# Softmax probabilities scaled on GpSimd before their transpose, instead of attention outputs scaled after it

## The diff under test

GpSimd multiplies the exponentials of each pair in place by the pair's inverse sums, and the transpose of a pair waits for that (`s_share`). VectorE inverts the sums pair by pair, after the bias of the pair that follows. The transposes of the inverse row, its copy and the division are gone; ScalarE and VectorE take `xT_hi` and `xT_lo` straight from the sums' bank. The copies of transposed pairs out of their banks are two on VectorE and two on ScalarE for a tile, where they were three and one.

```diff
@@ GpSimd
-                        if i >= 2:
-                            second_rows(n - 2, i % 2)
...
-                        pool.wait_ge(s_inv, n * 2 + 2)
-                        pool.wait_ge(s_iturn, n + 1)
-                        pool.tensor_tensor(
-                            out=inv_row[:, :, :],
...
-                            op=ALU.mult).then_inc(s_irow, 1)
+                        blocks = slice(0, 2) if i else slice(0, 1)
+                        for hp in range(HP):
+                            pool.wait_ge(s_inv, b * (2 * QT * HP) + 2 * (i * HP + hp + 1))
+                            exps = score[:, 2 * hp:2 * hp + 2, blocks, :].rearrange("p a s n -> p a (s n)")
+                            pool.tensor_tensor(
+                                out=exps, in0=exps,
+                                in1=sum_inv[:, hp, :].rearrange("p (h a) -> p h a", a=1)
+                                .to_broadcast([P, 2, (blocks.stop - blocks.start) * P]),
+                                op=ALU.mult).then_inc(s_share, 1)
@@ ScalarE
-                            if i and h == 1:
-                                take_last(n - 1, i - 1)
+                            if i and h in (1, 3):
+                                take(n - 1, i - 1, 2 + h // 2)
...
-                                take_inverse(n - 2, inverse_bank(0))
...
-                            if i >= 2 and h == H - 1:
-                                first_rows(n - 2, i % 2)
+                            if i and h == H - 1:
+                                first_rows(n - 1, sums_bank(i - 1))
@@ VectorE
-            def divide(n, slot):
...
+            def invert_pair(pair):
+
+                n, hp = divmod(pair, HP)
+                dve.wait_ge(s_exp, pair * 2 + 2)
+                nc.vector.tensor_scalar(sum_eps[:, hp, :], exp_sum[:, n % 2, 2 * hp:2 * hp + 2], EPS, None, ALU.add)\
+                    .then_inc(s_inv, 1)
+                dve.wait_ge(s_inv, pair * 2 + 1)
+                if n:
+                    dve.wait_ge(s_share, pair - HP + 1)
+                nc.vector.reciprocal(sum_inv[:, hp, :], sum_eps[:, hp, :]).then_inc(s_inv, 1)
...
-                    if j >= 0 and hp == 2:
...
-                        invert_sums(n, n % 2)
-                    if j >= 0 and hp < HP - 1:
+                    if j >= 0 and hp < 2:
                         take(n, n % QT, hp)
                     if j + AHEAD < TT * HP:
                         ahead, pair = divmod(j + AHEAD, HP)
                         biased(ahead, ahead % QT, 2 * pair)
                         biased(ahead, ahead % QT, 2 * pair + 1)
+                    if 0 <= j + 2 < TT * HP:
+                        invert_pair(j + 2)
                     if j >= HP and hp == HP - 1:
-                        divide(n - 1, (n - 1) % 2)
-                last_rows(TT - 2, 0)
-                divide(TT - 1, 1)
+                        second_rows(n - 1)
+                second_rows(TT - 1)
                 copy_logits(0)
-                last_rows(TT - 1, 1)
@@ TensorE
                     def turn(i, hp):
 
                         n = b * QT + i
-                        pe.wait_ge(s_exp, n * H + (2 * hp + 2))
+                        pe.wait_ge(s_share, n * HP + (hp + 1))
...
-                    def turn_inverse(n, dst):
...
                         if j:
                             outputs((j - 1) // HP, (j - 1) % HP)
-                        if hp == 1:
-                            pe.wait_ge(s_tt, (b * QT + i) * H + (H + 8))
-                        if i and hp == 1:
-                            turn_inverse(b * QT + i - 1, inverse_bank(0))
...
-                turn_inverse(TT - 1, inverse_bank(TT - 1))
```

More of the change, by code:

```diff
@@ L97, in attention_moe_ffn @@
         x_row = sb(att, "x_row", [P, 2, HD])
-        inv_row = sb(att, "inv_row", [P, H, D])
-        inv_col = sb(att, "inv_col", [P, HD])
         neg_max = sb(att, "neg_max", [P, 2, H])
@@ L107, in attention_moe_ffn @@
         score = sb(band, "score", [P, H, 2, P])
+        sum_eps = sb(band, "sum_eps", [P, HP, 2])
+        sum_inv = sb(band, "sum_inv", [P, HP, 2])
         probT = sb(band, "probT", [P, 2, 2, 2, P])
@@ L181, in attention_moe_ffn @@
         s_xn = sem("s_xn")
[L182 to L186, removed]
+        s_share = sem("s_share")
         s_xt = sem("s_xt")
@@ L279, in sums_bank @@
             return bank[6 + n % 2]
-        def inverse_bank(n):
-            return bank[1 if n == TT - 1 else 2]
         def path(eng):
@@ L361, in _ @@
                         .then_inc(s_pbias, 1)
[L363 to L369, removed]
                 with pool.Fori(0, B) as b:
                     for i in range(QT):
[L373 to L380, removed]
-                        if i >= 2:
-                            second_rows(n - 2, i % 2)
-                        else:
-                            with pool.If(b):
-                                second_rows(QT + i - 2, i % 2)
-                        pool.wait_ge(s_inv, n * 2 + 2)
-                        pool.wait_ge(s_iturn, n + 1)
-                        pool.tensor_tensor(
-                            out=inv_row[:, :, :],
-                            in0=exp_inv[:, :].rearrange("p (h a) -> p h a", a=1).to_broadcast([P, H, D]),
-                            in1=ones[:, 0:D].rearrange("p (a d) -> p a d", a=1).to_broadcast([P, H, D]),
-                            op=ALU.mult).then_inc(s_irow, 1)
@@ L465, in _, with take, first_rows @@
             with act.If(banded_act):
-                def take_last(n, i):
+                def take(n, i, hp):
                     blocks = slice(0, 2) if i else slice(0, 1)
-                    act.wait_ge(s_tr, n * HP + (4 + HP))
-                    act.wait_ge(s_pv, n * HP + (HP - 2 + 2))
-                    nc.scalar.copy(probT[:, 1, :, blocks, :], bank[5][:, :].rearrange(
+                    act.wait_ge(s_tr, n * HP + (4 + hp + 1))
+                    act.wait_ge(s_pv, n * HP + (hp - 2 + 1 + 2))
+                    nc.scalar.copy(probT[:, hp % 2, :, blocks, :], bank[4 + hp % 2][:, :].rearrange(
                         "p (a s n) -> p a s n", a=2, s=2)[:, :, blocks, :])\
                         .then_inc(s_pta, 1)
[L475 to L482, removed]
+                def first_rows(n, src):
+                    act.wait_ge(s_pv, n * HP + (HP + 2))
                     nc.scalar.copy(xT_hi[:, :, bass.ds(n * P, P)],
-                                   x_row[:, slot, :].rearrange("p (k n) -> p k n", k=KT)).then_inc(s_xhi, 1)
+                                   src[:, :].rearrange("p (k n) -> p k n", k=KT)).then_inc(s_xhi, 1)
                 def attention_round(b, i, x):
@@ L507, in _ @@
                                                  accum_out=exp_sum[:, i % 2, h:h + 1]).then_inc(s_exp, 1)
-                            if i and h == 1:
-                                take_last(n - 1, i - 1)
-                            elif h == 1:
+                            if i and h in (1, 3):
+                                take(n - 1, i - 1, 2 + h // 2)
+                            elif h in (1, 3):
                                 with act.If(b):
-                                    take_last(QT - 1, QT - 1)
-                            if i >= 2 and h == 0:
-                                take_inverse(n - 2, inverse_bank(0))
[L515 to L519, removed]
-                            if i >= 2 and h == H - 1:
-                                first_rows(n - 2, i % 2)
+                                    take(QT - 1, QT - 1, 2 + h // 2)
+                            if i and h == H - 1:
+                                first_rows(n - 1, sums_bank(i - 1))
                             elif h == H - 1:
                                 with act.If(b):
[L524 to L527, removed]
+                                    first_rows(QT - 1, sums_bank(QT - 1))
+                for hp in (2, 3):
+                    take(TT - 1, QT - 1, hp)
                 act.wait_ge(s_sc, TT * HP)
                 round_up(0, 0, plain=True)
-                take_inverse(TT - 1, inverse_bank(TT - 1))
+                first_rows(TT - 1, sums_bank(TT - 1))
                 round_down(0, 0)
-                first_rows(TT - 1, 1)
             with act.Else():
@@ L737, in _ @@
         def _(dve):
-            for s, n in ((s_xdiv, 2), (s_icol, 2), (s_xrest, 2), (s_iturn, 1), (s_tt, 8), (s_tr, 4), (s_pt, 3), (s_pta, 1), (s_pv, 2), (s_xn, 1), (s_xt, 2),
+            for s, n in ((s_tt, 8), (s_tr, 4), (s_pt, 3), (s_pta, 2), (s_pv, 2), (s_xn, 1), (s_xt, 2),
                          (s_xlo, 1)):
@@ L817, in rows_rest, with second_rows @@
                     in1=f32(xT_hi[:, :, cols]), op=ALU.subtract).then_inc(s_xlo, 1)
-            def divide(n, slot):
[L821 to L827, removed]
+            def invert_pair(pair):
[7 more added lines that the diff above has]
+                nc.vector.reciprocal(sum_inv[:, hp, :], sum_eps[:, hp, :]).then_inc(s_inv, 1)
```

(45 more changed lines are left out.)

## The computation

```python
scores = scale * q @ k.T + bias                    # bias: ALiBi slopes, band of 96 and 8 global keys
scores = np.where(keep, scores, -1e9)
scores = scores - np.max(scores, axis=-1, keepdims=True)
a = np.exp(scores)
a = a / (np.sum(a, axis=-1, keepdims=True) + 1e-09)
x = a @ v                                          # rows gathered to (1536, 512)
logits = x @ w_gate                                # then Sinkhorn, 8 rounds -> P
out = sum(P[:, e:e+1] * (np.maximum(x @ w1[e], 0) @ w2[e]) for e in range(8))
h = out @ w_in
y = (h / (1 + np.exp(-1.702 * h))) @ w_out
```

## The kernel as it stood

| what | before |
|---|---|
| time, median of 3 runs | 1367.45 us (1367.45 to 1367.55) |
| the profiled execution's own time | 1367.98 us |
| its span in the trace | 1366.1 us |
| TensorE busy over the span | 1353.2 us (99%) |
| VectorE, ScalarE, GpSimd busy | 863.9, 494.4, 394.7 us |
| busy from 40 to 60 us: PE, DVE, ACT, POOL | 20.00, 15.91, 16.60, 6.85 us |
| same line of the transposes in the chain of waits, three tiles on end | starts at 28.35, 35.61, 42.87 us |
| VectorE adding epsilon to eight sums (L795), mean | 167 ns |
| GpSimd taking the rest `xT_lo` (L367, 128x512), mean | 1284 ns |
| granted TensorE clock, whole span | 0.999 |
| attention ends, first expert matmul starts | 95.03 us |

### One profiled run, no edit

One profiled execution on the slowest core, in us unless ns is written; L12 is line 12 of the kernel. 1 busy time (PEld: TensorE's weight loads), 2 busy tenths in 40 slices (PEclk: granted clock), 3 DMA queues, 4 the chain that ended last, 5 costly groups with the idle time before them and its releaser, 6 DMA issues.

```text
span 1366.1 us, 21107 instructions
## 1 busy us (share of the span) xinstructions
PE 1353.2 (99%) x7190; PEld 1207.8 (88%) x7190; DVE 863.9 (63%) x1625; ACT 494.4 (36%) x1015; POOL 394.7 (29%) x297
## 2 busy tenths in 40 slices
PE   8999999999999999999999999999999999999999
PEld 6778999999999999999999999999999998888888
DVE  6768676656655555565655555565565578666666
ACT  6863224333322222333332222333333245443332
POOL 2340322222333322222233332222223210233320
PEclk9999999999999999999999999999999999999999
DMA  7501000101011110000001110000000110011102
GB/s 257 207 32 32 32 31 32 32 31 32 32 35 43 46 31 31 31 31 31 31 31 45 38 41 31 31 31 31 32 32 31 48 46 1 31 32 46 36 13 93
DMA packets 19090, 60.73 MB, mean 44 GB/s; under 512 B 2624, under 2 KB 3648, under 8 KB 18496
## 3 DMA queue, kind: packets, MB, share of 16 engines
q1 hardware_dynamic: 19008, 59.80, 12.9%
HBM read 56.64 MB, written 3.15 MB: 44 GB/s over the span
## 4 chain that ended last, share of the span: by engine, by line
PE 96%; DVE 2%; ACT 1%; POOL 0%; issue 0%; DMA 0%; POOLq 0%; ACTq 0%; DVEq 0%
PE bank L1385 16%; PE bank L1386 16%; PE bank L1387 16%; PE bank L1326 14%; PE bank L1329 14%; PE bank L1328 14%; PE bank L1470 2%; PE bank L1455 2%; PE bank L1435 2%; PE bank L1479 0%; PE bank L1588 0%; POOL bias L360 0%; PE bank L1289 0%; DVE bank L1030 0%; DMA cnt_i<-counts 0%
## 5 line engine op out<-in xcount | busy, mean ns | idle before, releaser
L1385 PE MATMUL bank<-w_hi,hid_hi 128*128 128x512 f32 x960 | 374.5, 390 | 1.3 <-DVE hid_lo L1035 1.3
L1386 PE MATMUL bank<-w_lo,hid_hi 128*128 128x512 f32 x960 | 373.8, 389 | 0.0
L1387 PE MATMUL bank<-w_hi,hid_lo 128*128 128x512 f32 x960 | 373.7, 389 | 0.0
L1113 DVE SCALAR_TENSOR_TENSOR acc<-bank,prob,acc 128x512 f32<-128x512 f32 x336 | 252.0, 750 | 178.1 <-PE bank L1387 176.3
L416 POOL TENSOR_TENSOR w_lo<-raw_up,w_hi 128x1024 fp32r<-128x1024 f32 x40 | 97.2, 2430 | 787.0 <-ACT w_hi L446 787.0
L1326 PE MATMUL bank<-xT_hi,w_hi 128*128 128x384 f32 x704 | 237.8, 338 | 4.4 <-issue 2.3
L1329 PE MATMUL bank<-xT_hi,w_lo 128*128 128x384 f32 x704 | 237.2, 337 | 0.0
L1328 PE MATMUL bank<-xT_lo,w_hi 128*128 128x384 f32 x704 | 236.7, 336 | 0.0
L554 ACT COPY spare<-bank 128x384 f32<-128x384 f32 x72 | 34.5, 479 | 527.1 <-PE bank L1329 527.1
L1385 PEld LDWEIGHTS bank<-w_hi,hid_hi 128*128 128x128 f32 x960 | 180.2, 188 | 37.9 <-issue 2.0
L1387 PEld LDWEIGHTS bank<-w_hi,hid_lo 128*128 128x128 f32 x960 | 180.2, 188 | 37.6
(11 more groups left out here) (123 smaller groups left out, 1513.3 us busy)
## 6 DMA issues: line engine op xcount, KB each, us to landing
raw_up<-w_up SPq DMA_DIRECT2D x40, 512.0 KB, 3.2
raw_dn<-w_down SPq DMA_DIRECT2D x40, 512.0 KB, 3.3
k_sb<-k_band SPq DMA_DIRECT2D x6, 512.0 KB, 6.9
v_sb<-v_band SPq DMA_DIRECT2D x6, 512.0 KB, 7.7
y<-acc SPq DMA_DIRECT2D x12, 256.0 KB, 2.1
q_sb<-qT SPq DMA_DIRECT2D x8, 256.0 KB, 4.6
k_sb<-k_band SPq DMA_DIRECT2D x2, 1024.0 KB, 10.9
v_sb<-v_band SPq DMA_DIRECT2D x2, 1024.0 KB, 13.0
```

The lines of the kernel that those rows point to most:

```text
L1113: last = nc.vector.scalar_tensor_tensor(out=acc[:, i, :], in0=y, scalar=share, in1=acc[:, i, :], op0=ALU.mult, op1=ALU.add)
L1385: pe.matmul(dst, hi, w2_hi[:, j % 2, f, :], start=(f == 0), stop=False)
L1386: pe.matmul(dst, hi, w2_lo[:, j % 2, f, :], start=False, stop=False)
L1387: last = pe.matmul(dst, lo, w2_hi[:, j % 2, f, :], start=False, stop=(f == 1))
```

## Forecast, written ahead of the run

TensorE was taken to bound the attention. Ten wide tiles losing 1.05 us net each (10.5 us), plus about 1 us at the start, less about 0.5 us at the tail, gave 1378.5 us, range 1371 to 1385.

## Timing with the edit

The kernel now needs 1.1% more time.

| | before | after |
|---|---|---|
| median time | 1367.45 us | 1382.11 us (1381.21 to 1382.58) |
| ratio, 95% interval | 1 | 1.0106 [1.0094, 1.0118] |
| span of the profiled execution | 1366.1 us | 1380.7 us |
| TensorE busy, matmuls | 1353.2 us | 1352.8 us |
| first transpose of the attention starts | 10.37 us | 12.66 us (+2.29) |

The kernel is 14.66 us slower. In the traces the spans differ by 14.6 us, and 14.44 of that lie ahead of the first expert matmul; behind it the two traces run alike. The page of the kernel after opens with the busy times of the engines, and its part on the chain of waits shows GpSimd's multiplication (L362) in it with 3% of the span.

A forecast was written before the change was run, and what follows sets the result against it.

The forecast's parts named there:

- TensorE sets the pace: Attention stage, about 8 to 92 us: tiles follow each other every 7.26 us with almost no gap on TensorE.
- the removed transposes: Attention: four transposes of inverse sums fewer per tile; they hold TensorE's queue about 0.49 us a tile, 5.5 us in all.
- a ring of 4.16 us: Odd transposes: loop through scores, bias, inverse and GpSimd's multiplication takes 4.16 us against TensorE's 3.41, a 0.75 us wait twice a tile.
- ten wide tiles lose 10.5 us: Attention's wide tiles: 1.5 us lost and 0.45 won back, 1.05 us net each, 10.5 us for ten.
- the start costs 1 us: Attention's start: the first pair's multiplication behind GpSimd's bias tables adds about 1 us.
- the tail gives back 0.5 us: Attention's end: the shorter tail, without last transpose and division, gives back about 0.5 us.
- VectorE and ScalarE stay under the tile time: Attention tiles: VectorE and ScalarE stay under the new tile time of 8.3 us.
- The way to the other side: Attention: early inversions keep TensorE from waiting for GpSimd, about 1361.5 us; faster by over 0.2% had chance 0.11.

## Looking back

### Why the prediction was right, and where its terms were off

The main cause of the measured slowdown is that GpSimd's multiplication stands on a ring of dependences. In an odd step TensorE makes new scores, VectorE biases them and only then, in its own order, inverts the sums of the pair before, GpSimd multiplies that pair, and TensorE may transpose it only then. With the multiplication halved the kernel took 1374.20 us, with it left out 1367.72, with it whole 1382.11. A wide tile (one with all its keys, ten of the twelve) took 7.26 us before the change and 8.07 after it; with the multiplication halved it took 7.29 and with it left out 6.87. Of the 14.4 us that the traces show lost ahead of the experts, 10.1 lie between the start of tile 1 (the second tile) and the last transpose, and 4.8 ahead of tile 1; 0.5 came back behind the last transpose.

- **That TensorE sets the pace, and the removed transposes are worth 0.45 to 0.49 us a tile.** Right in kind, a little high: with the multiplication left out a wide tile took 6.87 us against 7.26, so 0.39. The forecast used 0.49 for one tile, but its 5.5 us in all and its sum go by about 0.45.
- **That a ring of 4.16 us replaces TensorE's own 3.41 us between odd transposes.** Right. The ring measured 4.08 and 3.99 us, and its terms came within about 0.1 us each: the multiplication took 1.04 us, where 1.05 to 1.28 was allowed and the sum holds 1.15. A wide tile grew by 0.81 us, not 1.05, since the ring is 0.12 us shorter than forecast and turns twice.
- **That ten wide tiles lose 10.5 us.** A little high: they lost 9.3, the last one counted up to its last transpose. That last tile lost 1.3 of it (5.25 us against 3.95), as its transposes are short of other work and the third waits 0.84 us for GpSimd. The narrow tile that opens the second batch was not in the sum; it lost 0.9 us (5.86 us against 5.00).
- **That the start costs 1 us.** This is the term that was mis-sized: it costs 4.8 us by the start of tile 1. GpSimd makes five tables of the scores' bias ahead of its first multiplication, and that delays the first transpose by 2.3 us. The forecast left out what follows: TensorE idles for 3.1 us and its granted clock then stands at 0.5 (1.2 GHz) from 12.7 to about 22 us. With idle matmuls in that gap the clock stayed at full and 2.2 us came back (1379.95 us). The Trainium skill, "TensorE: Matmul & The Clock Gate", Part 1, names the two levels, 1.2 GHz after an idle stretch and 2.4 GHz after a busy one; the trace agrees with both levels (0.50 and 1.00).
- **That the tail gives back 0.5 us.** The number was right and its reason was not: from the last transpose to the first expert matmul it was 5.36 us before and 4.84 after, but the first expert matmul waits in both kernels for GpSimd's rest of the first expert's weights, which the removed transpose and division do not hold up. The 0.52 us come from ScalarE, which no longer casts a tile of `xT_hi` between its last copy and those weights (copy to weights 1.00 us before, 0.48 after). That the sizes agree is luck.
- **That VectorE and ScalarE stay under the tile time.** Right: from 40 to 60 us they were busy 14.9 and 15.3 of 20 us.
- **The way to the other side, inversions early enough that TensorE never waits.** It is not had by moving them alone. With the inversions ahead of the bias in odd steps only, the kernel took 1376.61 us, with the wait moved to an even transpose; with them ahead of it in every step 1381.13 us, since VectorE then waits for each pair's exponentials before it biases the next. Whether an inversion ahead by a further pair would keep both away was not tried.

The sum came out at 1378.5 against 1382.1 us. By the traces it had 1.2 us too much for the wide tiles, 0.9 too little for the narrow one and 3.8 too little for the start, so its misses partly hid one another.

What is shown and what is inferred: the ring's length and its share of the tiles are shown by two sizes of the multiplication and by the traces; that GpSimd's load as such is not the cause is shown by three orders of VectorE's work with the same multiplications, at 7.62, 7.95 and 8.07 us a tile. The delay of the first transpose is shown by the trace and by the run with fewer tables on GpSimd (first transpose 0.9 us earlier), its price in the time only roughly, since that run's times (1379.13 to 1382.16 us) overlap those of the changed kernel.

### What to carry to other kernels

Before an operation is moved from behind the slowest engine's work to ahead of it, walk the whole loop from that engine back to itself through every in-order queue, add up the latencies, and compare with the engine's own work in the same stretch: here 4.03 us for the loop against 3.4 for TensorE's own work, while TensorE was idle an eighth of the time and the others about a quarter or more (from 40 to 60 us TensorE was busy 17.5 us, VectorE 14.9, ScalarE 15.3 and GpSimd 11.0). Where an operation stands in its engine's order matters as much as how long it takes: the same inversions of the softmax sums, placed at three points of VectorE's order, gave tiles of 7.62, 7.95 and 8.07 us. And look at what the first multiplication or copy stands behind at the kernel's start, since a gap there can cost twice, once in itself and once in TensorE's clock.

### What the runs showed of the hardware that was not expected

TensorE was idle 3.08 us in the kernel after, and its next transposes, from 12.66 us, ran at a granted clock of 0.5; it was still 0.5 from 20 to 22 us, though TensorE was busy for all of the time from 14 us on, and 1.00 from 24 us. With a gap of 2.20 us (fewer bias tables on GpSimd) it fell as well. The fall does not always come with the gap: with the multiplication halved TensorE idled 2.85 us and started again at 12.64 us, yet the clock was 1.00 from 12 to 14 us, 0.72 from 14 to 15 and 0.50 from 15 to 21, while TensorE was busy all the time from 14 us on. In the kernel with idle matmuls in the gap, and in the tiles, where the gaps are 0.5 to 1.0 us each, it never fell.

GpSimd's in-place product of a 128x512 tile by a broadcast of two numbers a row took 1.04 us in every order of VectorE's work that was tried, and its half size 0.61 us, so some 0.19 us of it are fixed (2 x 0.614 less 1.040, an estimate); the product of 128x2, in the kernel without the multiplication, took 0.195. The Trainium skill, "GPSIMD Engine Reference", section 4.1, puts elementwise work with two inputs on GpSimd at about twice VectorE's time. The traces agree for the operation that the change moved: the rest `xT_lo` of 128x512 took 1.28 us on GpSimd before the change and 0.67 us on VectorE after it, with one of VectorE's inputs in a bank, a ratio of 1.9. The broadcast product, at 1.04 us, is only 1.55 times those 0.67.
